# Routing layer one in two passes, the first inside the attention, with the two first weight loads split

## The chip, the cores and the metric

The kernel runs on one core of one Trainium2 chip. The metric is device time in microseconds (us), from the start to the end of one execution.

## What is computed

A causal linear attention with complex decays gives 3072 tokens of 384 values. Two mixture-of-experts layers follow. Each has 8 experts, and each token goes to one of them.

```python
x = attention(q, k, v, a_re, a_im)        # B, H, S, D = 4, 8, 768, 48 -> x: 3072 x 384
for layer in (1, 2):                      # own w_gate, w1, w2; layer 2 adds a bias per modality
    logits = x @ w_gate                   # 384 x 8
    e = argmax(logits); gate = softmax(logits)[e]
    x = gate * (relu(x @ w1[e]) @ w2[e])  # w1: 384 x 1024, w2: 1024 x 384, one pair per expert
```

## The kernel before

All arithmetic is float32. The instructions of each engine stand in the order in which the code writes them, and semaphores set who waits for whom. There are three blocks, with a join of all engines between them.

**The attention** (`attention_stage`) works on 12 tiles of 256 tokens, m = 0 to 11. VectorE does for each tile, in this order: `update(m)` (the running state), `copy_x(m-1, 1)` (the second half of the tile before: 128 tokens and their router logits out of PSUM), four `mask` operations on the scores, and `copy_x(m, 0)`. TensorE does `add_states`, `turn_back(m-1, 1)`, the scores (`score`, two PSUM buffers that `mask` frees), `answer(m, 0)`, `answer(m, 1)` and `turn_back(m, 0)`. For the tiles up to 10, the transposes of the next tile (`turn`) stand between these. The preparation of later tiles (decays, phases, `make_hats`) ends at tile 9, so VectorE has little to do in tiles 9 to 11. SyncE loads inputs and stores `at_x` into `x_dram[0]`.

**The routing of layer one** (`first_route`, tiles named `r_`) is a block of its own. The class `Route` does it on VectorE. `choose` finds the expert of each token by a chain of small operations, each of which waits for the one before (`then`). `gates` makes the softmax value. `spread` ranks the tokens by expert: TensorE counts them with two matmuls (`count_chosen`), a scan adds them up, and each token gets a place. `hots` writes one-hot tiles, and `fill` on TensorE turns them into lists by 24 x 2 matmul instructions. `order` makes the tables of experts, ends and counts, and `lists` copies the lists out of PSUM. Meanwhile SyncE loads the weights of experts 0 and 1, 3.1 MB each, in two transfers (`w1`, `w2`) each.

**The expert block** (`expert_layers`, tiles named `e_`) works through slots of up to 128 tokens that have one expert. Each layer has 31 slots, and those that are not needed are skipped. In slot n TensorE transposes the tokens of slot n+1 (`e_ps_x`), then does 48 matmul instructions with `w1` (`e_ps_h`) and 16 with `w2` (`e_ps_y`). ScalarE copies and applies the relu, VectorE scales by the gate (`e_y`) and in layer one makes the logits of layer two (eight `e_terms` operations). GpSimd issues the indirect transfers: `gather` of slot n+3's tokens (`e_x`), and the scatter of the result of slot n. Four gather buffers and two buffers of weights are there. The list position of an expert selects the buffer (even 0, odd 1), and SyncE loads the next expert into a buffer when the last slot of the one that held it is done.

At the head of the block SyncE issues the router weights of layer two (`e_terms`), the bias, and a transfer of zeros over all of `x_dram[1]` (`e_blank`, 4608 KB). GpSimd issues three gathers, and then waits until the zeros have landed (`blanked`) before it goes on to gather 3 and to the first scatter.

Layer two is routed in two passes already. A hook ahead of slot 24 of layer one routes the tokens of the first 22 slots (`EARLY`): it forms only whole slots of 128 tokens, and what is left over waits for the second pass. The second pass stands in hooks ahead of slots 0, 2 and 5 of layer two, and its result is needed from slot 8 (`WHOLE`) on. Layer two's first eight slots are written out, slot by slot; layer one's first twenty run in a loop (`STATIC`).

The counts of the router for the inputs of the reference are: layer one has 354, 406, 392, 388, 370, 421, 338 and 403 tokens for experts 0 to 7, which is 3, 4, 4, 4, 3, 4, 3 and 4 slots, 29 in all. Layer two uses experts 0, 1 and 6 alone, in 25 slots.

## Time and profile before

| | us |
|---|---|
| median of 3 runs | 976.63 |
| lowest and highest | 975.61, 978.94 |
| the profiled execution, its own time | 971.24 |
| its span | 969.6 |
| TensorE matmul busy (share of the span) | 860.1 (89%) |
| VectorE busy | 434.9 (45%) |
| ScalarE busy | 296.6 (31%) |
| GpSimd busy | 303.6 (31%) |

Times in the trace count from the start of the span. A row of the timeline merges like instructions in a row: its start, how long they took together, and in brackets how long the engine had been idle before and who released it.

### The profile page before, as it was taken

How to read it: one execution, taken by the hardware profiler on the slowest of the kernel's cores; microseconds unless marked ns; L12 is line 12 of the kernel's file. 1: busy time of each engine (PE TensorE's matmuls, PEld its weight loads, DVE VectorE, ACT ScalarE, POOL GpSimd, SP SyncE). 2: the span in 40 equal slices, each digit the busy share in tenths (PEclk: the TensorE clock that was granted, in tenths of full speed). 3: DMA queues.
4: the chain of work that ended last, by engine and by line, in shares of the span. 5: the costliest groups of instructions: out<-in, count | busy, mean ns of one | idle time of the engine just before them, and what ended most of it. 6: DMA issues, size and time to landing. Idle time of an engine off the chain costs nothing.

```text
span 969.6 us, 17506 instructions
## 1 busy us (share of the span) xinstructions
PE 860.1 (89%) x6096; PEld 711.5 (73%) x6097; DVE 434.9 (45%) x1075; ACT 296.6 (31%) x472; POOL 303.6 (31%) x338
## 2 busy tenths in 40 slices
PE   1469999989995389999999999996999999999995
PEld 0248788888895377788778887784888887788773
DVE  7679486785934733344334544864180000000000
ACT  6957696877441011111111111111110111111110
POOL 6564736446100123223222322142102222222221
PEclk9869999998998679999999999998999999999998
DMA  9243554723222773241404414045001141014320
GB/s 285 41 128 98 126 124 115 188 51 82 46 63 49 281 258 129 83 156 41 163 32 154 169 40 161 17 143 210 18 18 51 34 172 41 32 32 170 104 97 22
DMA packets 124704, 102.41 MB, mean 106 GB/s; under 512 B 94892, under 2 KB 114388, under 8 KB 124496
## 3 DMA queue, kind: packets, MB, share of 16 engines
q1 hardware_dynamic: 117392, 80.27, 27.5%
q0 software_dynamic: 7232, 21.05, 6.6%
q8 instruction: 53, 0.87, 0.4%
q14 instruction: 27, 0.22, 0.1%
HBM read 82.42 MB, written 20.05 MB: 106 GB/s over the span
## 4 chain that ended last, share of the span: by engine, by line
PE 62%; issue 1%; DMA 1%; POOL 0%; DVE 0%; ACT 0%; POOLq 0%
PE e_ps_h L1619 30%; PE e_ps_y L1628 29%; PE e_ps_x L1607 2%; PE e_ps_t L945 1%; DMA e_x<-x_dram,e_of 1%; POOL out_dram L1433 0%; DVE e_y L1519 0%; ACT e_x_t L1468 0%; PE e_ps_r L935 0%; PE e_ps_r L936 0%; POOL e_of L1414 0%; POOLq L1344 0%; POOLq L1431 0%; POOLq L1411 0%; POOLq L1417 0%
## 5 line engine op out<-in xcount | busy, mean ns | idle before, releaser
L1619 PE MATMUL e_ps_h<-e_x_t,all_w 128*128 128x128 f32 x2592 | 302.3, 277 | 4.1 <-issue 4.1
L1619 PEld LDWEIGHTS e_ps_h<-e_x_t,all_w 128*128 128x128 f32 x2592 | 297.6, 194 | 4.9 <-issue 4.9
L1628 PE MATMUL e_ps_y<-all_w,e_h 128*128 128x384 f32 x864 | 287.6, 486 | 0.0
L1628 PEld LDWEIGHTS e_ps_y<-all_w,e_h 128*128 128x128 f32 x864 | 160.0, 190 | 100.2
L1519 DVE TENSOR_SCALAR e_y<-e_ps_y,all_t_gate 128x384 f32<-128x384 f32 x54 | 33.4, 618 | 397.3 <-PE e_ps_y L1628 394.3
L1479 ACT ACTIVATE e_h<-e_ps_h 128x512 f32<-128x512 f32 x108 | 64.5, 598 | 241.0 <-PE e_ps_h L1619 241.0
L1468 ACT COPY e_x_t<-e_ps_x 128x384 f32<-128x384 f32 x56 | 26.8, 479 | 308.5 <-PE e_ps_x L1607 308.5
L1525 DVE SCALAR_TENSOR_TENSOR e_terms<-e_y,e_wg 128x384 f32<-128x384 f32 x232 | 113.5, 553 | 1.4
L1433 POOL DMA_INDIRECT x_dram<-e_y,e_to x29 | 34.1, 1175 | 196.0 <-DVE e_y L1519 185.7
L1433 POOL DMA_INDIRECT out_dram<-e_y,e_to x25 | 25.5, 1021 | 196.5 <-DVE e_y L1519 194.8
L1418 POOL DMA_INDIRECT e_x<-x_dram,e_of x59 | 63.2, 1072 | 48.5 <-POOL e_of L1414 48.5
L731 PE MATMUL at_ps_s<-at_q_t,at_k_t 96*128 96x128 f32 x384 | 52.0, 280 | 6.0 <-DVE at_scores L606 3.8
L731 PEld LDWEIGHTS at_ps_s<-at_q_t,at_k_t 96*128 96x128 f32 x384 | 47.3, 194 | 7.9 <-issue 6.6
L1607 PEld LDWEIGHTS e_ps_x<-all_ident,e_x 128*128 128x128 f32 x168 | 22.2, 146 | 32.4 <-issue 15.1
L753 PE MATMUL at_ps_s<-at_tot_l,at_suffix 128*128 128x384 f32 x24 | 13.1, 636 | 36.7 <-POOL at_tot_l L301 36.6
L1607 PE MATMUL e_ps_x<-all_ident,e_x 128*128 128x128 f32 x168 | 29.0, 284 | 15.9 <-DMA e_x<-x_dram,e_of 10.8
L790 PE MATMUL at_ps_y<-at_scores,at_vs 128*64 128x128 f32 x384 | 36.8, 278 | 3.9 <-issue 3.9
L459 ACT COPY at_k_t<-at_ps_t 96x512 f32<-96x512 f32 x48 | 27.9, 581 | 39.6 <-PE at_ps_t L744 39.6
L287 POOL TENSOR_TENSOR at_wb<-at_wb,at_re 128x768 f32<-128x768 f32 x12 | 24.3, 2047 | 46.2 <-ACT at_wb L403 46.2
L719 PE MATMUL at_ps_u<-at_vb,at_k_hat 128*96 128x96 f32 x384 | 37.6, 260 | 0.0
L719 PEld LDWEIGHTS at_ps_u<-at_vb,at_k_hat 128*96 128x96 f32 x384 | 36.5, 176 | 0.0
L301 POOL TENSOR_TENSOR at_tot_l<-at_ls 128x768 f32<-128x768 f32 x12 | 31.4, 2637 | 14.7 <-DVE at_ls L538 14.7
(231 smaller groups left out, 990.9 us busy)
## 6 DMA issues: line engine op xcount, KB each, us to landing
all_w<-in_moe_w_dram SPq DMA_DIRECT2D x26, 1536.0 KB, 10.2
at_re<-in_a_re_dram SPq DMA_DIRECT2D x12, 384.0 KB, 3.9
at_im<-in_a_im_dram SPq DMA_DIRECT2D x12, 384.0 KB, 4.7
at_q<-in_q_dram SPq DMA_DIRECT2D x12, 384.0 KB, 4.9
at_k<-in_k_dram SPq DMA_DIRECT2D x12, 384.0 KB, 5.2
at_vb<-in_v_dram SPq DMA_DIRECT2D x24, 192.0 KB, 3.5
at_vs<-in_v_dram SPq DMA_DIRECT2D x48, 96.0 KB, 3.1
x_dram<-at_x SPq DMA_DIRECT2D x48, 96.0 KB, 2.2
```

Source lines behind the costliest of these rows:

```text
L301: nc.gpsimd.tensor_tensor(tot_l[:, n % 2], both[0], both[1], ALU.add).then_inc(tot_made, 1)
L719: last = nc.tensor.matmul(ps_u[0:R, at:at + R], k_hat[:, r, h, j].rearrange("p z d -> p (z d)"), vb[:, n % 2, :, h, j * D:(j + 1) * D], st ...
L731: last = nc.tensor.matmul(ps_s[i % 2][:, h * P:(h + 1) * P], k_t[:, n % 2, half * HP + h, at], q_t[:, n % 2, half * HP + h, at], start=Tru ...
L790: last = nc.tensor.matmul(ps_y[h % 2 * HALF:(h % 2 + 1) * HALF, pair * P:(pair + 1) * P], vs[:, n % 2, c, h], scores[:, c, h], start=True, ...
L1418: pool.indirect_dma_start(x[L][:, j], None, x_dram[L], bass.IndirectOffsetOnAxis(ap=of[L][:, j:j + 1], axis=0), bounds_check=bound).then_i ...
L1433: pool.indirect_dma_start(x_dram[L + 1], bass.IndirectOffsetOnAxis(ap=to[L][:, j:j + 1], axis=0), y[L][:, j], None, bounds_check=bound, oo ...
L1479: nc.scalar.activation(h[:, b * FB:(b + 1) * FB].rearrange("p c t -> p (c t)"), ps_h[b][:], ACT.Relu).then_inc(h_act, 1)
L1519: nc.vector.tensor_scalar(y[L][:, j], ps_y[j % 2][:, 0:DO], tab(L, n)["gate"][:, bass.ds(n, 1)], None, ALU.mult).then_inc(y_ready, 1)
L1525: last = nc.vector.scalar_tensor_tensor(out=terms[:, k], in0=y[L][:, j], scalar=1.0, in1=wg[:, k], op0=ALU.mult, op1=ALU.mult, accum_out=e ...
L1607: last = nc.tensor.transpose(ps_x[j % 2][:, c * P:(c + 1) * P], x[L][:, j, c * P:(c + 1) * P], const["ident"][:])
L1619: last = nc.tensor.matmul(ps_h[f // FB][:, f % FB * P:(f % FB + 1) * P], w1_sb[:, b, c, f * P:(f + 1) * P], x_t[:, j % 2, c], start=(c == ...
L1628: last = nc.tensor.matmul(ps_y[j % 2][:, 0:DO], h[:, f], w2_sb[:, b, f], start=(f == 0), stop=(f == FC - 1))
```

## The change

- `first_route` is gone. `Route` takes the number of token tiles of each pass (`spans`), and its first pass now stands in the attention, over tiles 0 to 15 of 24 (`SOON` = 16, 2048 tokens). `choose` stands at the end of VectorE's tile 9, `gates`, `spread` and `make_code` at the end of tile 10, `hots` in tile 11 ahead of `copy_x(11, 0)`, `order` behind it, and `lists` behind the last `copy_x`. TensorE has `count_chosen` in tile 10 and `fill` (16 x 2 instructions) at its end.
- The second pass takes what is left and tiles 16 to 23. `choose` stands ahead of slot 0 of layer one, `gates`, `spread`, `hots` and `order` ahead of slot 2, `lists` and the bias of the remaining slots ahead of slot 5; TensorE's `count_chosen` ahead of slot 2 and `fill` (24 x 2) ahead of slot 5. The table of this pass is needed from slot 8 on.
- The first pass forms whole slots only. By the router's counts of the first 2048 tokens these are 1, 2, 2, 2, 1, 2, 1 and 2 for experts 0 to 7: 13 slots. The second pass takes the experts from 7 down to 0, with 2 slots each. That is again 29 slots, but with 16 loads of an expert in layer one where there were 8. These loads have no condition.
- Expert 0 is loaded by ScalarE's queue at the end of tile 9, as are the modality numbers. The weight buffers now lie in the memory of the attention's input ring (`ring`), and the first pass's tiles in `arena`. Expert 1 is loaded by SyncE at the head of the expert block, ahead of `e_terms`, the bias and the zeros.
- The first eight slots of layer one are written out, as layer two's are.

The core of the diff:

```diff
@@ attention_stage, ScalarE, end of tile m
+                    if m == N - 3:
+                        act.wait_ge(cleared, 1)
...
+                            act.dma_start(ids[j * HALF:(j + 1) * HALF], rows[j]).then_inc(ids_loaded, 16)
+                        act.wait_ge(hats, 40)
+                        first_expert(act, 0)
+                        route.exponent(act, 1, 0, route.spans[0])
@@ attention_stage, VectorE
                     each((make_hats,), b[:1])
+                    if m == N - 1:
+                        route.hots(dve, 1)
                     copy_x(m, 0)
                     each((exponents,), a[1:])
+                    if m == N - 3:
+                        clear_arena()
+                        route.prepare(dve, nc.vector)
+                        route.choose(dve, 0, route.spans[0], None, False)
+                    if m == N - 2:
+                        route.gates(dve, 1, 0, route.spans[0])
+                        route.spread(dve, 1, True, 0, *spare)
+                        make_code()
+                route.order(dve, table, 0)
                 copy_x(N - 1, 1)
...
+                route.lists(dve, 1, table, 0, cells, ready)
@@ attention_stage, TensorE
+                    if m == N - 2:
+                        pe.wait_ge(t_free, counts_in + 1)
+                        route.count_chosen(pe, 1, *spare)
                     turn_back(m, 0)
...
                 turn_back(N - 1, 1)
+                pe.wait_ge(t_free, cells_in + 1)
+                route.fill(pe, 1, cells)
@@ expert_layers, constants
+SOON = 16
-    LOADS = (0, 4)
-    STATIC = ((0, 20), (WHOLE, 24))
+    LOADS = (0, 8)
+    STATIC = ((WHOLE, 20), (WHOLE, 24))
@@ expert_layers, SyncE
+                def load_next(L, k, e, held_by):
+                    sp.wait_ge(w_loaded[k % BUFFERS], 32 * (k // BUFFERS + LOADS[L]))
+                    before = sp.value_load(held_by, min_val=0, max_val=NSLOT)
+                    sp.wait_ge(slot_done, count(before - 1 + BASE[L], credit=2))
+                    sp.sem_inc(granted, 1)
+                    load_expert(sp, weights, k % BUFFERS, e, w1s[L], w2s[L])
+
+                load_expert(sp, weights, 1, 1, w1s[0], w2s[0])
                 sp.dma_start(terms[:].rearrange("p e d -> p (e d)"),
...
+                for k in range(2, E):
+                    load_next(0, k, k, tables[0][0]["ends"][0:1, k - 2:k - 1])
+                sp.wait_ge(ready[0], 2)
...
-                for k in range(BUFFERS, E):
-                    load(0, t0, k, t0["ends"][0:1, k - 2:k - 1], 0)
+                for k in range(E, 2 * E):
+                    load_next(0, k, 2 * E - 1 - k, t0["ends"][0:1, k - 2:k - 1])
@@ expert_layers, GpSimd
+                    if (L, n) == (0, WHOLE - AHEAD):
+                        pool.wait_ge(ready[0], 2)
@@ expert_layers, ScalarE
+                    if (L, n) == (0, 1):
+                        first.exponent(act, 2, first.spans[0], first.T)
@@ expert_layers, VectorE
+                    if (L, n) == (0, 0):
+                        first.choose(dve, first.spans[0], first.T, None, True)
+                    if (L, n) == (0, 2):
+                        first.gates(dve, 2, first.spans[0], first.T)
+                        first.spread(dve, 2, False, 1, within(first.T), over_all(first.T))
+                        first.hots(dve, 2)
+                        first.order(dve, tables[0][1], 1)
+                    if (L, n) == (0, 5):
+                        first.lists(dve, 2, tables[0][1], 1, cells, ready[0])
+                        biases(1, slice(WHOLE, NSLOT))
@@ expert_layers, TensorE
+                    if (L, n) == (0, 2):
+                        first.count_chosen(pe, 2, within(first.T), over_all(first.T))
+                    if (L, n) == (0, 5):
+                        first.fill(pe, 2, cells)
```

How this moves the instructions, at three places. First VectorE at the last tile of the attention. `at_mid` is `update(11)`, `at_x` and `all_logit` are a `copy_x`, `at_scores` a `mask`. Before:

```order
L623 TENSOR_TENSOR at_mid<-at_carry,at_ps_u 96x8x48
L643 COPY at_x<-at_ps_n 128x384
L644 TENSOR_REDUCE all_logit<-at_ps_n 128x8
L606 TENSOR_TENSOR at_scores<-at_ps_s,at_causal 128x512 x4
L643 COPY at_x<-at_ps_n 128x384
L644 TENSOR_REDUCE all_logit<-at_ps_n 128x8
L643 COPY at_x<-at_ps_n 128x384
L644 TENSOR_REDUCE all_logit<-at_ps_n 128x8
L699 TENSOR_SCALAR all_token<-all_token 64x24
```

And now, from the end of `make_code` on (all tiles of the first pass are named `all_arena`):

```order
L693 TENSOR_SCALAR all_token<-all_token 64x24
L697 SCALAR_TENSOR_TENSOR all_arena<-all_arena,all_token 128x24
L633 TENSOR_TENSOR at_mid<-at_carry,at_ps_u 96x8x48
L653 COPY at_x<-at_ps_n 128x384
L654 TENSOR_REDUCE all_logit<-at_ps_n 128x8
L616 TENSOR_TENSOR at_scores<-at_ps_s,at_causal 128x512 x4
L1119 TENSOR_TENSOR all_arena<-all_row,all_arena 128x16x32
L1124 TENSOR_TENSOR all_arena<-all_arena 128x16x32
L1127 TENSOR_TENSOR all_arena<-all_arena 128x16x32
L1132 TENSOR_TENSOR all_arena<-all_row,all_arena 128x1024 x2
L653 COPY at_x<-at_ps_n 128x384
L654 TENSOR_REDUCE all_logit<-at_ps_n 128x8
```

The masks of tile 11 now stand behind the whole of `gates`, `spread` and `make_code`, and the five operations of `hots` between the masks and `copy_x(11, 0)`.

TensorE at the end of tile 10 and the start of tile 11, before:

```order
L744 MATMUL at_ps_t<-all_ident,at_k_hat 96x2x64 x4
L744 MATMUL at_ps_t<-all_ident,at_q_hat 96x2x64 x4
L805 MATMUL at_ps_n<-at_spread,at_y_t 128x104 x4
L719 MATMUL at_ps_u<-at_vb,at_k_hat 96x96 x16
L805 MATMUL at_ps_n<-at_spread,at_y_t 128x104 x4
L731 MATMUL at_ps_s<-at_q_t,at_k_t 128x128 x16
```

And now:

```order
L784 MATMUL at_ps_t<-all_ident,at_k_hat 96x2x64 x4
L784 MATMUL at_ps_t<-all_ident,at_q_hat 96x2x64 x4
L997 MATMUL at_ps_t<-all_arena,all_before 128x128
L998 MATMUL at_ps_t<-all_arena,all_ones 128x128
L845 MATMUL at_ps_n<-at_spread,at_y_t 128x104 x4
L759 MATMUL at_ps_u<-at_vb,at_k_hat 96x96 x16
L845 MATMUL at_ps_n<-at_spread,at_y_t 128x104 x4
L771 MATMUL at_ps_s<-at_q_t,at_k_t 128x128 x16
```

The two counting matmuls went ahead of `turn_back(10, 0)`; the scores of tile 11 (x16) still stand in one row.

SyncE from the routing to the head of the expert block, before:

```order
L1184 DMA all_w<-in_moe_w_dram 128x3x1024
L1185 DMA all_w<-in_moe_w_dram 128x8x384
L1184 DMA all_w<-in_moe_w_dram 128x3x1024
L1185 DMA all_w<-in_moe_w_dram 128x8x384
L1206 UNCONDITIONAL_BRANCH
L1364 UNCONDITIONAL_BRANCH
L1376 DMA e_terms<-in_moe_w_gate_dram 128x3072
L1379 DMA e_bias<-in_moe_modality_bias_dram 128x16
L1383 DMA x_dram<-e_blank 3072x1x384
```

And now, from the last stores of the attention on:

```order
L244 DMA x_dram<-at_x 64x384 x10
L204 UNCONDITIONAL_BRANCH
L1391 UNCONDITIONAL_BRANCH
L1245 DMA all_ring<-in_moe_w_dram 128x3x1024
L1246 DMA all_ring<-in_moe_w_dram 128x8x384
L1411 DMA e_terms<-in_moe_w_gate_dram 128x3072
L1414 DMA e_bias<-in_moe_modality_bias_dram 128x16
L1418 DMA x_dram<-e_blank 3072x1x384
```

One expert's two transfers now stand in the expert block, ahead of the three small jobs of its head.

## Rows read from the trace of the kernel before

**Rows 1.** The page, chain of work that ended last, shares by engine
```profile
PE 62%; issue 1%; DMA 1%; POOL 0%; DVE 0%; ACT 0%; POOLq 0%
```

**Rows 2.** Timeline, 310 to 336 us: start, us, engine, line, operation, [idle before]
```profile
310.03 0.26 POOL L913 MEMSET r_going<- 128x192 f32 x1 [62.96 <-POOLq L202]
...
335.13 0.18 DVE L1162 TENSOR_SCALAR all_t_modality<-r_code_i 128x31 int32<-128x31 int32 x1
335.79 0.34 SPq L1376 DMA_DIRECT2D e_terms<-in_moe_w_gate_dram  x1
```

**Rows 3.** Timeline, VectorE in the routing block
```profile
310.56 0.35 DVE L967 TENSOR_REDUCE r_top<-all_logit 128x24 f32<-128x192 f32 x1 [3.43 <-POOL r_going L916]
...
312.87 0.34 DVE L995 TENSOR_REDUCE r_gate<-r_numer 128x24 f32<-128x192 f32 x1
...
319.30 0.19 DVE L1047 CAST r_part<-r_part_i 128x48 f32<-128x48 int32 x1
...
333.75 0.26 DVE L1147 COPY r_sums<-r_ps_t 128x96 f32<-128x96 f32 x1
```

**Rows 4.** Timeline, VectorE and TensorE in tile 11
```profile
293.92 0.55 DVE L623 TENSOR_TENSOR at_mid<-at_carry,at_ps_u 96x384 f32<-96x384 f32 x1 [2.07 <-PE at_ps_u L719]
...
298.52 0.44 PE L790 MATMUL at_ps_y<-at_scores,at_vs 128*64 128x128 f32 x4
```

**Rows 5.** Stretches: PE, PEld, DVE, ACT, POOL busy (x), PEclk, DMA share, GB/s
```profile
296.00:306.00 10.00, 8.43 (x102) 7.64 (x100) 3.15 (x6) 1.17 (x2) 0.00 (x0) 1.00 0.09 21
...
671.00:681.00 10.00, 5.06 (x22) 4.44 (x23) 3.11 (x15) 0.96 (x2) 1.32 (x2) 0.50 0.72 276
```

**Rows 6.** Source line L1192 (the `w2` load), 11 issues, from issue to landing
```profile
DMA to landing us min/median/max: 10.2/11.2/12.8
```

**Rows 7.** Source line L1418 (gathers), 379 to 400 us, beside a weight load
```profile
DMA to landing us min/median/max: 6.5/6.5/6.5
```

**Rows 8.** Source line L1418 (gathers), 440 to 465 us, with no weight load
```profile
DMA to landing us min/median/max: 3.1/3.2/3.2
```

**Rows 9.** The page, transfers by line: KB each, us to landing
```profile
x_dram<-e_blank SPq DMA_DIRECT2D x1, 4608.0 KB, 15.7
e_terms<-in_moe_w_gate_dram SPq DMA_DIRECT2D x1, 1536.0 KB, 6.5
```

**Rows 10.** Timeline, SyncE, the load of expert 2
```profile
380.79 0.43 SPq L1192 DMA_DIRECT2D all_w<-in_moe_w_dram  x1
```

**Rows 11.** Timeline, the first slots of layer one
```profile
339.31 1.05 POOL L1418 DMA_INDIRECT e_x<-x_dram,e_of  x1 [0.82 <-POOL e_of L1414]
...
344.29 0.90 PE L1607 MATMUL e_ps_x<-all_ident,e_x 128*128 128x128 f32 x3 [0.43 <-issue]
...
358.08 0.49 PE L1607 MATMUL e_ps_x<-all_ident,e_x 128*128 128x128 f32 x3
358.40 5.52 PE L1619 MATMUL e_ps_h<-e_x_t,all_w 128*128 128x128 f32 x48
...
359.79 0.40 POOL L1414 COPY e_of<-all_t_of 128x1 int32 x1 [16.49 <-issue]
361.00 1.05 POOL L1418 DMA_INDIRECT e_x<-x_dram,e_of  x1 [0.81 <-POOL e_of L1414]
...
368.93 0.49 PE L1607 MATMUL e_ps_x<-all_ident,e_x 128*128 128x128 f32 x3
```

**Rows 12.** Timeline, the first slots of layer two
```profile
671.86 1.66 PE L1607 MATMUL e_ps_x<-all_ident,e_x 128*128 128x128 f32 x6 [4.72 <-issue]
677.60 7.24 PE L1619 MATMUL e_ps_h<-e_x_t,all_w 128*128 128x128 f32 x48 [4.08 <-issue]
...
701.43 0.22 DVE L995 TENSOR_REDUCE r_gate<-r_numer 128x9 f32<-128x72 f32 x1
...
725.46 1.34 DVE L1519 TENSOR_SCALAR e_y<-e_ps_y,all_t_gate 128x384 f32<-128x384 f32 x2 [0.74 <-DVE all_t_expert L1139]
```

**Rows 13.** The chain in order of time, `fill` of layer two's second pass
```profile
733.62 6.89 PE e_ps_t L945 x62
```

More of the change, by code:

```diff
@@ L1027, in spread @@
[L1027 to L1028 removed]
+            out=upto, in0=self.start[:].unsqueeze(2).to_broadcast([P, E, T]), scalar=float(P),
+            in1=upto, op0=ALU.mult, op1=ALU.add))
+        self.then(dve, nc.vector.tensor_tensor(rank, upto.rearrange("p e t -> p t e"),
+                                               within.rearrange("p (t e) -> p t e", e=E), ALU.add))
@@ L1115, in order @@
+            self.then(dve, nc.vector.tensor_copy(table["list"][:], self.listed[:, g]))
+        upto = E if self.forced and not g else both
+        self.then(dve, nc.vector.tensor_copy(table["ends"][:, 0:upto], self.ends[:, g, 0:upto]))
+        if g:
             self.then(dve, nc.vector.tensor_reduce(self.last[:], self.ends[:, g].rearrange("o (k b) -> o b k", b=2),
```

472 lines of the change are left out of this document (243 added, 229 removed).

## The prediction, made before the changed kernel was run

> **What bounds the kernel now.** I read the page first: nine tenths of the chain that ended last is TensorE where it is named at all, and the rest is hidden by it [rows 1]. So a time counts only where TensorE stands still or gets more to do. Then I read the timeline at the three joints. Between the attention and the expert block TensorE has almost nothing: the routing block runs from 310.03 to the first instruction of the next block at 335.79 us, 25.8 us [rows 2], and VectorE's chain of small operations fills it [rows 3]. In the expert block a slot takes 10.85 us (358.08 to 368.93) without a hole [rows 11]. The reader is to see that the routing block is pure cost, and that the slots have no slack: each thing that is put into them on TensorE, or that comes late for it, counts in full.
>
> **Part 1, the routing block goes: -25.8 us** [rows 2]. What follows is what comes back.
>
> **Part 2, the attention gets longer: +10.4 us.** I follow VectorE tile by tile, with the durations of the old routing block, less about 0.07 us for each wide operation, as it has 16 token tiles now and not 24.
> - End of tile 9: six memsets (about 1.0 us) and `choose` (312.87 - 310.56 = 2.3 us [rows 3], here 2.0). That is 3.1 us in a hole as wide as that at the end of tile 10, 2.07 us [rows 4], so `update(10)` is 1.0 us late and, through the masks, TensorE's scores about 0.75 us.
> - Tile 10: `count_chosen` waits for ScalarE's copy of a transposed tile and adds two matmuls, together 0.75 us ahead of `turn_back(10, 0)`.
> - End of tile 10: `gates` and `spread` (312.87 to 319.49, 6.6 us [rows 3]) and `make_code` (0.45) are 7.0 us in a hole of 2.07 us [rows 4]. Queued behind them on VectorE are `update(11)`, `copy_x(10, 1)` and the masks, and for the masks waits TensorE: two score buffers are filled, then it stands still for about 4 us. I get the first `answer` of tile 11 at 304.4 instead of 298.52 us [rows 4], 5.9 us late with the two shifts above.
> - Tile 11: `hots` (2.05 + 2.2 us) stands where VectorE waited 5 us for `turn_back(11, 0)`: hidden. `order` (2.2) delays only the last `copy_x` and the store. The end is set by TensorE: `turn_back(11, 1)` ends near 312.1, `fill` is 32 instructions at 6.89/62 us [rows 13] = 3.6 us, `lists` is 335.31 - 333.75 = 1.6 us [rows 3], and the join 0.5 us [rows 2]. The expert block starts at 317.8 us. That is 7.8 us after 310.03.
> - The granted clock is 1.00 (2.4 GHz) in this stretch before [rows 5]. TensorE now stands still for 4 us in it. At the head of layer two it stood still for 4.7 and 4.1 us, and the clock was at 0.50 (1.2 GHz) from 671 to 681 us [rows 5, 12]; there the 48 instructions of the first slot took 7.24 us, against 5.52 us at full clock [rows 11, 12]. At half clock about 2.6 us of the tail's matmul time is paid once more. Bounds: 0 if the clock holds, 6 if it stays low through `fill`. I take 2.6.
> - ScalarE issues four transfers at the end of tile 9, about 3 us of its queue. Its next copy is due 3.7 us after `cleared` comes, so I count nothing; without that cover up to 1 us. The stores queue on SyncE behind nothing new.
>
> So the block starts near 320.4 us: 25.8 - 10.4 = **15.4 us gained**.
>
> **Part 3, the head of the expert block: +8.0 us.** SyncE's queue now has 3.1 MB of weights ahead of `e_terms`, the bias and the zeros. Let B be the block's start (335.79 before).
> - Gathers: one that is issued beside a weight load lands after 6.5 us, one without after 3.2 [rows 7, 8]. Gather 1 goes out at B + 3.5 (339.31) and lands at B + 9.9, where TensorE used it at B + 8.5 (344.29) [rows 11]: +1.3 us.
> - The zeros: before, `e_terms` took 6.5 us and the zeros 15.7 [rows 9], and GpSimd, which waits for the zeros, went on at 359.79, B + 24.0, after 16.49 us [rows 11]. Now w1 and w2 land at about B + 11.7 (0.5 + 11.2 [rows 6]), `e_terms` about 4.7 later, the zeros some 13.8 after that: B + 30.2. Gather 3 goes out at B + 32.6 (2.4 us later, as at 361.00 [rows 11]). The load of expert 2 is in flight by then, so it lands after 6.4 us, at B + 39. TensorE wants these tokens at the start of slot 2: before B + 33.1 (368.93 [rows 11]), now B + 34.5. It waits **4.5 us**, with slot 2's own work behind the wait. Bounds: 1.3 if gather 3 lands in 3.2 us, 7 if the zeros are 2.5 us slower.
> - A wait of 4.5 us again drops the clock: +2.2 us, between the 1.7 us of layer two's first slot (7.24 - 5.52) and what the tail takes; 0 if not.
>
> The Trainium skill, "DMA: Bandwidth & Descriptors" (Queues, rings and completion order), says that a DMA engine takes turns between its queues packet by packet. By that a gather beside a load would get half of the engine at once and land some 1 us later than alone, and the wait at slot 2 would be 2 us; the row has 3.3 us, and I go by the row.
>
> **Part 4, sixteen loads instead of eight: +1.8 us.** Where the next expert has two slots (21.7 us), a load that needs 12 us is hidden. Experts 4 and 6 have one slot in the first pass, and the loads of 5 and 7 must fit under it. Such a load lands at 380.79 + 11.2 = 392.0 us [rows 6, 10], and the products that follow one slot would want it at 358.40 + 3 x 10.85 = 390.95 [rows 11]: 1 us late, say 0.9 each. Bounds: 0 (10.2 us [rows 6]) and 2.6 each (12.8 us). The gathers become slower beside the loads (6.5 us), which three slots of lead hide.
>
> **Part 5, TensorE's second pass: +5.5 us.** `fill` with 24 x 2 = 48 instructions at 6.89/62 us [rows 13] is 5.3 us, in the row of the slots, and `count_chosen` 0.2. VectorE's work hides: layer two's same hook took 24.0 us (701.43 to 725.46 [rows 12]) without a hole on TensorE. Here it is shorter: `gates` and `spread` 6.6, `hots` 6.4, `order` 4.8, 17.8 us in all, behind 4.9 us of logits. The scale of slot 2 is then done 24 us after the end of slot 1, and TensorE needs it after 27.4. `choose`, `lists` and the bias fit into the 5 to 6 us that VectorE waits in each slot.
>
> The number of slots stays: whole slots first, the rest rounded up, makes 13 + 16 = 29. Would one more be needed, it would cost 10.85 us.
>
> **The sum:** -15.4 + 8.0 + 1.8 + 5.5 = -0.1 us. On the span of 969.6 that is 969.5, and 971.1 in the profiled execution's own time. The median of the runs is 5.4 us above that one, and I carry that over: 976.5 us. A measurement of this kernel can tell about 0.3% (2.9 us) from no change.
>
> **The rivals.**
> - *The holes are shorter than I think* (faster). The clock may hold through waits of 4 us, and gather 3 may go out beside little traffic. Without both clock terms (-4.8) and with gather 3 in 3.2 us (-3.2) the kernel gets 8 us faster, 968.5. For it: all three terms come from other places of the trace.
> - *The written-out head stalls on code* (slower). Layer two's first slots are written out, and its head has holes of 4.72 and 4.08 us that no semaphore explains [rows 12]; layer one, in a loop, had none of this size. With eight slots written out and a 3 MB load in flight the same holes would add up to 8.8 us, of which the wait for the gathers covers some 2: 7 us, 983.5. It decides if TensorE's first product starts over 3 us after its first transposes. Against it: layer one's block is entered with a wait for its first gather, 3.2 to 6.5 us from issue [rows 7, 8], in which code can come. The Trainium skill, "Runtime: NRT & Kernel Launch" (Instruction fetch mechanics), says that a taken branch out of the fetched window stalls until the page has come. By that rule each written-out slot could stall, but no hole like this stands in layer two's other slots, so I give it only the head.
> - *The tail or the loads are worse* (slower). Half clock through `fill` (+3.4) and loads at 12.8 us (+3.4): 983.
> - *VectorE is late for slot 4* (slower). If its hook takes over 21 us, TensorE waits for the scale of slot 2; at 24 us it would be +3: 979.5.
> - *Only the sizes cancel otherwise*: the sum stays within 2.9 us.
>
> **How the numbers follow.** Forecast, within 0.3%: 0.38. Shorter holes: 0.30. Code at the head 0.14, tail or loads 0.13, VectorE 0.05, together 0.32. The range takes in the bounds of Parts 2 to 4 to both sides, about -9 and +9.5 us: 967.5 to 986. Faster 0.30, same 0.38, slower 0.32.
>
> **What would show it.** The expert block's first transfer should start at 320.4 us (317.8 if the clock holds), the first `answer` of tile 11 near 304.4. GpSimd should stand still until B + 31 and TensorE for 4 to 5 us ahead of slot 2's transposes. The chain should have two waits of about 1 us ahead of slots 8 and 11, and 5.3 us of `e_ps_t` ahead of slot 5. The prediction is wrong if the block starts after 324 us, if slot 2 doesn't wait, or if the slots are not 29.

## The result, and the profile after

The changed kernel takes 965.91 us (median of 4 runs, 960.26 to 966.62), the one before, timed beside it, 976.12 us (974.15 to 978.94). The ratio is 0.9881, 95% interval 0.9836 to 0.9926: faster by 1.2%, some 10 us. I had forecast no change, with a range that began at 967.5 us.

A good third of that came from a place that the prediction does not touch. To see it, the span is cut at five marks that every profile has: the start of `copy_x` of tile 9 (the last of the attention before the first inserted step), GpSimd's first copy in the expert block, the start of slot 2's products with `w2` (`e_ps_y`), the end of layer one, and the start of layer two's first products with `w2`. Each number is a difference of two rows of a timeline (60.4 is 335.90 - 275.52, for instance):

| us | A: to `copy_x(9, 0)` | B: to the block | C: to slot 2 | D: to layer one's end | E: layer two's head | F: to the end |
|---|---|---|---|---|---|---|
| before, profiled | 275.5 | 60.4 | 38.7 | 292.5 | 17.5 | 284.9 |
| before, second profile (e12) | 285.2 | 60.4 | 38.0 | 292.5 | 18.8 | 284.9 |
| the prediction | 275.5 | 45.0 | 46.7 | 299.8 | 17.5 | 284.9 |
| changed, profiled | 280.8 | 44.1 | 42.0 | 299.1 | 13.9 | 284.8 |
| changed, second profile (e1) | 280.7 | 41.3 | 42.3 | 299.2 | 14.3 | 284.9 |

B to F together are 694.1 and 694.6 us before, and 683.9 and 682.0 us in the changed kernel: 10 to 13 us less, which is what the medians show. A moves from one execution to the next, in both kernels, with nothing changed; I come back to it under e12.

The page of the changed kernel, the chain of work that ended last, by engine and its first lines:

```profile
PE 58%; DMA 5%; issue 1%; POOL 1%; POOLq 0%; SPq 0%; DVE 0%
PE e_ps_h L1682 28%; PE e_ps_y L1691 27%; DMA all_ring<-in_moe_w_dram 2%; DMA x_dram<-e_blank 2%; PE e_ps_t L1009 2%; PE e_ps_x L1670 2%; DMA e_x<-x_dram,e_of 1%; POOL e_x L1456 0%; POOL out_dram L1471 0%; POOL e_of L1452 0%; SPq L1245 0%; POOLq L1347 0%; DVE e_y L1561 0%; POOL e_blank L1494 0%; PE e_ps_r L998 0%
```

Where [rows 1] had 1% of DMA it is now 5%: the load of expert 1, the zeros and a gather have come onto the chain.

The attention's end on the timeline of the changed kernel, VectorE (start us, us, engine, line, operation, [idle before]):

```profile
280.79 0.56 DVE L653 COPY at_x<-at_ps_n 128x384 f32<-128x384 f32 x1 [5.57 <-PE at_ps_n L845]
...
284.08 0.54 DVE L633 TENSOR_TENSOR at_mid<-at_carry,at_ps_u 96x384 f32<-96x384 f32 x1
...
297.34 0.56 DVE L653 COPY at_x<-at_ps_n 128x384 f32<-128x384 f32 x1 [7.04 <-PE at_ps_n L845]
...
297.91 0.27 DVE L1058 TENSOR_REDUCE all_arena<-all_arena 128x16 f32<-128x128 f32 x1
...
304.77 0.55 DVE L633 TENSOR_TENSOR at_mid<-at_carry,at_ps_u 96x384 f32<-96x384 f32 x1
```

and TensorE in the same stretch:

```profile
298.39 2.93 PE L759 MATMUL at_ps_u<-at_vb,at_k_hat 128*96 128x96 f32 x32 [1.09 <-issue]
...
306.63 3.75 PE L771 MATMUL at_ps_s<-at_q_t,at_k_t 96*128 96x128 f32 x16 [2.61 <-DVE at_scores L616]
310.32 0.70 PE L830 MATMUL at_ps_y<-at_scores,at_vs 128*64 128x128 f32 x4
...
318.99 3.73 PE L1009 MATMUL at_ps_t<-all_arena 128*128 128x96 f32 x32
```

`gates`, `spread` and `make_code` stand in one row from 297.91 to 304.77, 6.9 us, and `update(11)` behind them; TensorE waits 2.61 us for the masks. The hole of 1.09 us ahead of the states' products (`at_ps_u`), which the profile calls `issue`, is a wait too. TensorE stands there at one instruction that asks for two semaphores, that of the states and that of the `v` values of tile 11. The last of these values lands at 298.30 us and the products start at 298.39. In all eight profiles of the changed kernel and its variants the products start 0.09 us behind that landing. The four transfers of `at_vs` for this tile took 7.9 to 12.3 us from issue to landing, beside expert 0's load; before, without it, they took 3.0 to 3.1 us. No run moves that load, so this is read from the traces and not tested. The first `answer` of tile 11 comes 29.5 us after `copy_x(9, 0)`, where I had worked out 28.9. Stretches of the same trace, with the columns of [rows 5]; the granted clock is 0.50 (1.2 GHz) right behind the wait and 1.00 (2.4 GHz) in the head's slots, among which TensorE waited too:

```profile
306.00:312.00 6.00, 5.37 (x32) 5.17 (x34) 3.31 (x6) 0.00 (x0) 0.00 (x0) 0.50 0.13 33
...
340.00:380.00 40.00, 38.14 (x237) 30.33 (x236) 30.59 (x98) 6.47 (x12) 7.13 (x11) 1.00 0.75 280
```

The head of the expert block, GpSimd and then TensorE (B, the block's first transfer, is at 324.82; in the experiments B is GpSimd's first copy in the block, 0.1 us later):

```profile
354.44 0.18 POOL L1452 COPY e_of<-all_arena 128x1 int32<-128x1 int32 x1 [21.93 <-DMA x_dram<-e_blank]
355.43 1.04 POOL L1456 DMA_INDIRECT e_x<-x_dram,e_of  x1 [0.80 <-POOL e_of L1452]
```

```profile
334.20 0.90 PE L1670 MATMUL e_ps_x<-all_ident,e_x 128*128 128x128 f32 x3 [1.07 <-DMA e_x<-x_dram,e_of]
334.99 7.98 PE L1682 MATMUL e_ps_h<-e_x_t,all_ring 128*128 128x128 f32 x48
...
361.01 0.55 PE L1670 MATMUL e_ps_x<-all_ident,e_x 128*128 128x128 f32 x3 [1.86 <-DMA e_x<-x_dram,e_of]
```

The zeros let GpSimd go on at B + 29.6, gather 3 goes out at B + 30.6 and lands 5.5 us later, and TensorE waits 1.86 us. Then layer one's slots, with `fill` of the second pass and the two late loads:

```profile
393.79 5.49 PE L1009 MATMUL e_ps_t<-e_slot_hot,e_row_hot 128*128 128x96 f32 x48
```

```profile
432.42 5.62 PE L1682 MATMUL e_ps_h<-e_x_t,all_ring 128*128 128x128 f32 x48 [0.27 <-DMA all_ring<-in_moe_w_dram]
465.74 5.62 PE L1682 MATMUL e_ps_h<-e_x_t,all_ring 128*128 128x128 f32 x48 [0.51 <-DMA all_ring<-in_moe_w_dram]
```

The brackets show 0.27 and 0.51 us; counted from the transposes ahead of them, the products start 0.4 and 0.7 us later than in the other slots.

And the head of layer two, whose rows before are [rows 12]:

```profile
670.39 0.52 PE L1670 MATMUL e_ps_x<-all_ident,e_x 128*128 128x128 f32 x3 [4.38 <-issue]
671.34 0.87 PE L1670 MATMUL e_ps_x<-all_ident,e_x 128*128 128x128 f32 x3 [0.43 <-issue]
672.15 2.92 PE L1682 MATMUL e_ps_h<-e_x_t,all_ring 128*128 128x128 f32 x14
675.97 4.06 PE L1682 MATMUL e_ps_h<-e_x_t,all_ring 128*128 128x128 f32 x34 [0.89 <-issue]
```

Before, 4.08 us stood between the first transposes and the first products. Now 0.43 us stands ahead of the second three transposes and 0.89 us after 14 products. Nothing in the change touches layer two.

### The profile page after: what moved, and what is told of

Same layout as the page of the kernel before. It is cut to its first block, busy times and chain, and to the rows that moved or that the text cites. A ratio compares the mean times of both kernels' runs of the same rounds, so it can differ in the third digit from the quotient of the medians.

```text
span 964.7 us, 17453 instructions
## 1 busy us (share of the span) xinstructions
PE 869.9 (90%) x6130; PEld 719.6 (75%) x6131; DVE 448.3 (46%) x1133; ACT 294.9 (31%) x472; POOL 298.4 (31%) x334
## 4 chain that ended last, share of the span: by engine, by line
PE 58%; DMA 5%; issue 1%; POOL 1%; POOLq 0%; SPq 0%; DVE 0%
PE e_ps_h L1682 28%; PE e_ps_y L1691 27%; DMA all_ring<-in_moe_w_dram 2%; DMA x_dram<-e_blank 2%; PE e_ps_t L1009 2%; PE e_ps_x L1670 2%; DMA e_x<-x_dram,e_of 1%; POOL e_x L1456 0%; POOL out_dram L1471 0%; POOL e_of L1452 0%; SPq L1245 0%; POOLq L1347 0%; DVE e_y L1561 0%; POOL e_blank L1494 0%; PE e_ps_r L998 0%
## 5 line engine op out<-in xcount | busy, mean ns | idle before, releaser
L1682 PE MATMUL e_ps_h<-e_x_t,all_ring 128*128 128x128 f32 x2592 | 302.4, 277 | 1.7 <-issue 0.9
L1682 PEld LDWEIGHTS e_ps_h<-e_x_t,all_ring 128*128 128x128 f32 x2592 | 297.3, 194 | 3.0 <-issue 2.9
L1691 PE MATMUL e_ps_y<-all_ring,e_h 128*128 128x384 f32 x864 | 287.6, 486 | 0.0
L1691 PEld LDWEIGHTS e_ps_y<-all_ring,e_h 128*128 128x128 f32 x864 | 160.0, 190 | 100.2
L1561 DVE TENSOR_SCALAR e_y<-e_ps_y,all_t1b_gate 128x384 f32<-128x384 f32 x17 | 10.5, 617 | 174.0 <-PE e_ps_y L1691 174.0
L1561 DVE TENSOR_SCALAR e_y<-e_ps_y,all_t0b_gate 128x384 f32<-128x384 f32 x21 | 13.0, 618 | 110.9 <-PE e_ps_y L1691 109.0
L771 PEld LDWEIGHTS at_ps_s<-at_q_t,at_k_t 96*128 96x128 f32 x384 | 49.4, 202 | 11.2 <-issue 10.2
L793 PE MATMUL at_ps_s<-all_arena,at_suffix 128*128 128x384 f32 x24 | 13.1, 636 | 36.8 <-POOL all_arena L303 36.7
L759 PE MATMUL at_ps_u<-at_vb,at_k_hat 128*96 128x96 f32 x384 | 40.6, 272 | 1.1 <-issue 1.1
L759 PEld LDWEIGHTS at_ps_u<-at_vb,at_k_hat 128*96 128x96 f32 x384 | 39.3, 187 | 1.2 <-issue 1.2
L830 PE MATMUL at_ps_y<-at_scores,at_vs 128*64 128x128 f32 x384 | 37.5, 283 | 2.2 <-issue 2.2
L289 POOL TENSOR_TENSOR all_arena<-all_arena,all_ring 128x768 f32<-128x768 f32 x12 | 24.1, 2024 | 47.7 <-ACT all_arena L405 47.7
```

Source lines behind the costliest of these rows:

```text
L759: last = nc.tensor.matmul(ps_u[0:R, at:at + R], k_hat[:, r, h, j].rearrange("p z d -> p (z d)"), vb[:, n % 2, :, h, j * D:(j + 1) * D], st ...
L771: last = nc.tensor.matmul(ps_s[i % 2][:, h * P:(h + 1) * P], k_t[:, n % 2, half * HP + h, at], q_t[:, n % 2, half * HP + h, at], start=Tru ...
L830: last = nc.tensor.matmul(ps_y[h % 2 * HALF:(h % 2 + 1) * HALF, pair * P:(pair + 1) * P], vs[:, n % 2, c, h], scores[:, c, h], start=True, ...
L1682: last = nc.tensor.matmul(ps_h[f // FB][:, f % FB * P:(f % FB + 1) * P], w1_sb[:, b, c, f * P:(f + 1) * P], x_t[:, j % 2, c], start=(c == ...
L1691: last = nc.tensor.matmul(ps_y[j % 2][:, 0:DO], h[:, f], w2_sb[:, b, f], start=(f == 0), stop=(f == FC - 1))
```

## The experiments

Each ratio is to the kernel before, timed beside the run. It took 977.8 us (17 runs) beside e1 to e4, 974.2 (17) beside e5 to e8 and 977.8 (28) beside e9 to e12. So times of different groups compare by their ratios only.

**e1, the changed kernel again.** No edit.

> The changed kernel once more, unchanged. In its first profiled execution the granted clock was at 0.50 from 244.5 to 251.4 us, in the attention, where nothing is changed, and tile 9 of the attention was 5.3 us later than before. Theory 1 (this moves from one execution to the next): the 0.50 stretch is elsewhere in this profile, copy_x of tile 9 starts near 275.5 us again and not at 280.8, and the ratio stays at 0.988 plus or minus 0.003. Theory 2 (the change causes it, through its new buffers): the stretch stands at the same place and copy_x(9, 0) starts at 280.8 us again. The rest should repeat: from copy_x(9, 0) to the expert block's first transfer 44.0 us, the wait ahead of slot 2's transposes 1.9 us, and the hole ahead of layer two's first products 0.9 us and not 4.1.

965.9 us, ratio 0.9899 (0.9869 to 0.9928). The 0.50 stretch stood at the same place (244.4 to 251.2) and `copy_x(9, 0)` at 280.74, which spoke for theory 2; e12 decided it. B was 41.3 us and not the 44.0 expected, 2.9 us shorter than in the first profile, because the granted clock fell ahead of the wait and not behind it: the states' products took 4.53 instead of 2.93 us, VectorE was busy meanwhile anyway, and the wait that followed was 0.61 instead of 2.61 us. The head's wait was 2.31 us (1.86 in the first profile). At layer two's head the holes were short again: 0.31 us ahead of the products and 0.24 after 14 of them.

**e2, the zeros waited for later.**

```diff
                 route.prepare(pool, nc.gpsimd)
-                pool.wait_ge(blanked, 16)
...
                         gather(L, n + AHEAD, (j + AHEAD) % DEEP)
+                    if isinstance(n, int) and (L, n) == (0, 0):
+                        pool.wait_ge(blanked, 16)
                     pool.wait_ge(scattered[L][j], i * 16)
```

> GpSimd's wait for the zeros moves from ahead of the slots to behind slot 0's gather and ahead of its scatter. Theory (the wait for the zeros is what makes slot 2 late): gather 3 goes out near B + 15 instead of B + 30.6, TensorE's 1.86 us wait ahead of slot 2's transposes is gone, slot 0's scatter still goes out only at B + 30, and the kernel is 2 us faster than the changed one (0.2%). Rival 1 (the gathers themselves are slow beside the loads): a wait of over 1 us stays ahead of slot 2 or moves to slot 3, and no gain. Rival 2 (the scatters, now later than a gather that was ahead of them, hold up VectorE's scale): a new wait at slot 3 or 4, slower by 1 to 3 us.

963.1 us, ratio 0.9854 (0.9828 to 0.9880). C is 39.8 us instead of 42.0 to 42.3. GpSimd and TensorE, from the timeline:

```profile
338.68 1.04 POOL L1456 DMA_INDIRECT e_x<-x_dram,e_of  x1 [0.80 <-POOL e_of L1452]
358.57 0.59 POOL L1467 COPY e_to<-all_arena 128x1 int32<-128x1 int32 x1 [18.85 <-DMA x_dram<-e_blank]
```

```profile
363.49 0.49 PE L1671 MATMUL e_ps_x<-all_ident,e_x 128*128 128x128 f32 x3
```

Gather 3 goes out at B + 9.3 (I had expected B + 15), the 18.85 us for the zeros follow it, and slot 2's transposes wait for nothing. No new wait stands at slots 3 to 5. The theory holds; the rivals fall. The median is 2.8 us under that of e1, but the intervals overlap: it is the stretch C that shows the gain.

**e3, counts early.**

```diff
                         mask(m, 1, half)
+                    if m == N - 2:
+                        route.gates(dve, 1, 0, route.spans[0])
+                        route.spread(dve, 1, True, 0, *spare)
+                        dve.sem_inc(s_free, 1)
+                        make_code()
                     each((exponents,), a[:1])
...
                             turns(m, 2 * c + half, 2 * c + half + 1)
+                    if m == N - 2:
+                        after(pe, s_free, counts_in - 1)
+                        route.count_chosen(pe, 1, *spare, s_full)
                     answer(m, 0)
```

> The count matmuls of the routing's first pass go into the row of score buffers, right behind tile 10's scores, and gates, spread and make_code into the 7.0 us in which VectorE waited for turn_back(10, 0); nothing is left out. Theory (in the changed kernel the 6.8 us of gates, spread and make_code at the end of tile 10 make TensorE wait, and the wait lowers the clock): the 2.61 us wait ahead of tile 11's second scores is gone, the granted clock stays at 1.00 from 296 to 318 us of the old times, the stretch from copy_x(9, 0) to the block's first transfer shrinks from 44.0 to 37.5 us (2.6 of wait, 1.1 of the hole ahead of add_states, 2.8 of clock), and the kernel is 6 us faster than the changed one (0.6%). Rival 1 (the clock falls there anyway, because the scores of the last tile leave TensorE idle between them): only 2.6 us, 0.3%. Rival 2 (fill waits for hots instead, the end of the tail being VectorE's): under 2 us.

964.2 us, ratio 0.9876 (0.9847 to 0.9905); B is 38.6 us, 5.5 and 2.7 us under the two profiles of the changed kernel. TensorE:

```profile
293.16 2.93 PE L762 MATMUL at_ps_u<-at_vb,at_k_hat 128*96 128x96 f32 x32 [1.54 <-issue]
...
296.82 3.97 PE L774 MATMUL at_ps_s<-at_q_t,at_k_t 96*128 96x128 f32 x32
```

The wait is gone and the scores run as before. The hole ahead of the states' products stays (1.54 us, again until `v` lands), so B misses the expected 37.5 by 1.1. The medians can't tell e3 from the changed kernel, as A varies by more than that.

**e4, the kernel before with expert 1's load at the head.**

```diff
-            for e in range(2):
-                load_expert(sp, weights, e, e, w1_1, w2_1)
+            load_expert(sp, weights, 0, 0, w1_1, w2_1)
...
+                load_expert(sp, weights, 1, 1, w1s[0], w2s[0])
                 sp.dma_start(terms[:].rearrange("p e d -> p (e d)"),
```

> The kernel before, with one edit: the load of expert 1's weights goes from the routing block to the head of the expert block, ahead of e_terms, the bias and the zeros, as in the changed kernel. Theory (the head costs 3.2 us, as the changed kernel's trace has it): the second transposes start 0.9 us later after the block's start, GpSimd goes on at B + 29.6 instead of B + 24.0, gather 3 lands 5.5 us after its issue, TensorE waits 1.9 us ahead of slot 2, and the kernel is 3.2 us slower than the one before (0.3%). Rival (the prediction's sizes): zeros at B + 30.2, gather 3 out at B + 32.6, a wait of 4.5 us and then a lower clock, 8 us (0.8%). Third: with expert 0's load still in the short routing block, and weights in other buffers, nothing to be seen: under 1 us.

978.4 us, ratio 1.0007 (0.9985 to 1.0030). C is 40.5, 1.8 and 2.5 us over the two profiles of the kernel before; the medians show no difference, where 3.2 us was expected. GpSimd goes on at B + 30.1, but gather 3 lands in 3.1 us, since no other load is in flight yet (the next is issued at B + 46), and slot 2 is only 0.25 us late; the wait for gather 1 is 1.78 us, where 0.43 stood [rows 11]. So of the head's cost the load itself makes rather more than half. The expected 1.9 us at slot 2 needs the load of expert 2 beside it as well.

**e5, e6, more code ahead of the block.** An unused semaphore is incremented 64 or 160 times.

```diff
                 pe.sem_inc(slot_done, 2)
+                for _ in range(64):
+                    pe.sem_inc(padded, 1)
```

> The kernel before, with 64 increments of an unused semaphore on TensorE ahead of the expert block's first transposes, where TensorE waits 10.8 us for the first gather anyway: the code behind them is 64 instructions further on, nothing else differs. Theory (the 4.08 us hole between layer two's first transposes and its first products is a fetch of code, and where it falls depends on the place of the code): the hole changes by over 1 us or moves in between the products, as in the changed kernel (0.9 us there); the rest of the expert block keeps its times. Rival (the hole comes from what the block waits for, tables or data): 4.1 us again at the same place.

> The same with 160 increments. Theory: again another hole at the head of layer two than 4.08 us, and another one than with 64; among none, 64 and 160 there are at least two sizes that differ by over 1 us. Rival: 4.1 us in all three.

e5: 977.9 us, ratio 1.0045 (1.0014 to 1.0075); e6: 992.8 us, 1.0194 (1.0155 to 1.0233). The heads of layer two, TensorE, first with 64 and then with 160:

```profile
675.16 1.71 PE L1610 MATMUL e_ps_x<-all_ident,e_x 128*128 128x128 f32 x6 [4.61 <-issue]
680.97 6.97 PE L1622 MATMUL e_ps_h<-e_x_t,all_w 128*128 128x128 f32 x48 [4.10 <-issue]
```

```profile
694.98 1.66 PE L1610 MATMUL e_ps_x<-all_ident,e_x 128*128 128x128 f32 x6 [4.29 <-issue]
697.17 8.54 PE L1622 MATMUL e_ps_h<-e_x_t,all_w 128*128 128x128 f32 x48 [0.53 <-ACT e_x_t L1469]
```

A shift of 64 leaves the hole at 4.10 us, so e5 alone looks like the rival; one of 160 closes it. The edit adds no wait or transfer, it moves the code and delays the block. That speaks for the place of the code; e9 and e10 try it in other ways.

The traces name the instruction. Between the transposes and the products TensorE's queue has one conditional branch, that of `pe.If(e & 1)`, which picks the buffer of weights for the slot. Its record by source line in the kernel before, in e10 (below), in the changed kernel and in e6, durations in ns:

```profile
L1638 PEldq COMPARE_BRANCH  x1: 3869/3869/3869, 673.4 to 673.4; - x1
L1704 PEldq COMPARE_BRANCH  x1: 3848/3848/3848, 681.7 to 681.7; - x1
L1701 PEldq COMPARE_BRANCH  x1: 248/248/248, 671.6 to 671.6; - x1
L1641 PEldq COMPARE_BRANCH  x1: 243/243/243, 696.6 to 696.6; - x1
```

This branch takes 3.85 to 3.94 us in the five profiles with the long hole (before, e4, e5, e10, e12) and 0.25 us in e1 and e9 too. While each of the five long ones lasts, one transfer of the kind `instruction`, 16 KB, is made (before: from 674.95 to 675.87 us, 1.7 us ahead of the first product); during none of the short ones is there one. So the hole is a fetch of code at a branch, and the theory holds. But the edit costs more than I took it for: the block's first transposes start at B + 10.2 with 64 and B + 25.1 with 160, that is 0.16 us for each increment counted from the block's start, where I had counted on the wait of 7.2 us to hide them.

**e7, half loads.**

```diff
-                    load_expert(sp, weights, k % BUFFERS, e, w1s[L], w2s[L])
+                    part = F // 2 if k in (5, 7) else F
...
```

> The changed kernel, but the loads of experts 5 and 7 in the first pass bring half of each weight matrix (so those slots multiply partly with the weights of an earlier expert; the work on TensorE is the same). Theory (a whole load is 0.4 to 0.7 us late for the expert behind a single slot): the waits ahead of the products of slots 8 and 11 are gone, 1.1 us in all, and slot 3's to layer one's last product takes 298.0 us instead of 299.1. Rival (the waits there are for something else, the gathers): both stay.

959.5 us, ratio 0.9852 (0.9814 to 0.9891). D is 297.8 instead of 299.1: both waits are gone, 1.3 us. The same products as at 432.42 above:

```profile
425.14 0.49 PE L1676 MATMUL e_ps_x<-all_ident,e_x 128*128 128x128 f32 x3
425.47 5.52 PE L1688 MATMUL e_ps_h<-e_x_t,all_ring 128*128 128x128 f32 x48
```

**e8, both edits of e2 and e3.**

> The changed kernel with both edits: the zeros waited for behind gather 3, and counts, gates, spread and make_code inside tile 10. Theory (the two gains add up, being at different places): from copy_x(9, 0) to the block 38.6 us instead of 41.3 to 44.1, from there to the products of slot 2 39.8 instead of 42.0, the rest the same; 5 to 8 us under the changed kernel, a ratio of 0.981 to the kernel before. Rival (the shorter tail brings the block's transfers closer to the weights' load, and the head takes it back): the head is 42 us again and the sum gains under 4 us.

961.2 us, ratio 0.9861 (0.9828 to 0.9894). C is 40.1, as expected. B is 40.4 and not 38.6: without a wait for the masks the clock fell all the same, behind the hole of 1.69 us ahead of the states' products, which took 4.53 us. Granted clock in that stretch of e8:

```profile
300.00:304.00 4.00, 3.93 (x27) 3.96 (x28) 0.00 (x0) 0.00 (x0) 0.00 (x0) 0.57 0.22 54
```

Adding up B and C, it is 5.7 and 3.1 us ahead of the first and second profile of the changed kernel. Its ratio is the lower one, but the intervals overlap, and the expected 0.981 lies outside its own.

**e9, the kernel before with written-out slots.**

```diff
-    STATIC = ((0, 20), (WHOLE, 24))
+    STATIC = ((WHOLE, 20), (WHOLE, 24))
```

> The kernel before, with one edit: layer one's first eight slots written out instead of looped, as in the changed kernel, with nothing else of it (no second pass, eight loads). Theory (the changed kernel's shorter hole at the head of layer two comes from its code standing elsewhere): the 4.08 us hole ahead of layer two's first products has another size or place than in the kernel before, between 0 and 5 us, and the eight slots themselves take 10.85 us each. Rival 1, the prediction's (written-out slots stall at the head of layer one, 7 us): the products of slot 0 start over 3 us after the first transposes. Rival 2 (the shorter hole comes from the loads or the second pass): 4.1 us again.

972.3 us, ratio 0.9946 (0.9924 to 0.9967): this line alone, in the kernel before, is worth 5 us. E is 13.4 instead of 17.5 and 18.8 us. Layer one's head and layer two's, TensorE:

```profile
351.30 1.85 PE L1607 MATMUL e_ps_x<-all_ident,e_x 128*128 128x128 f32 x6 [11.71 <-DMA e_x<-x_dram,e_of]
353.56 6.96 PE L1619 MATMUL e_ps_h<-e_x_t,all_w 128*128 128x128 f32 x48 [0.40 <-issue]
...
678.94 1.64 PE L1607 MATMUL e_ps_x<-all_ident,e_x 128*128 128x128 f32 x6 [4.36 <-issue]
681.06 7.04 PE L1619 MATMUL e_ps_h<-e_x_t,all_w 128*128 128x128 f32 x48 [0.47 <-issue]
```

0.47 us where 4.08 stood. In layer one's head a hole of 0.40 us appears, but the products start 2.3 us after the first transposes (353.56 - 351.30), as before (345.20 - 342.96 = 2.2): my rival of written-out code that stalls there falls.

**e10, the changed kernel with 128 increments.**

> The changed kernel with 128 increments of an unused semaphore on TensorE ahead of the expert block's first transposes. In the kernel before, 160 of them made the block's first transposes 18 us later and 64 made them 3 us later, since the code behind them was not there. Theory (a fetch of code at the head of the block is held up by the transfers issued there, and whether one falls there depends on the place of the code): the first transposes or the first products are late by 3 to 20 us, or, where no fetch falls in the head, by under 1 us; the hole at layer two's head changes from 0.9 us. Rival (the 18 us were the work of the increments themselves): late by about 128/160 of 18.6 us, 15 us, and 64 increments would have cost 7 us, not 3.

979.2 us, ratio 1.0028 (1.0009 to 1.0046), 13 us slower than the changed kernel. C is 52.3 us, and D and E are 1.3 and 3.1 us longer than in its first profile (the wait for the first of the two late loads is 1.68 us here).

```profile
342.93 0.87 PE L1673 MATMUL e_ps_x<-all_ident,e_x 128*128 128x128 f32 x3 [22.14 <-issue]
...
685.80 7.03 PE L1685 MATMUL e_ps_h<-e_x_t,all_ring 128*128 128x128 f32 x48 [3.85 <-issue]
```

The first transposes come 19.9 us after the block's start, again 0.16 us for each increment. So the rival is right about layer one's head: that is the increments' own work, and the theory, a fetch that the transfers hold up there, falls. (The rival's figures were off, since the first 7.2 us hide.) At layer two's head 3.85 us stand again, in the branch, with written-out slots and all: the written-out form does not close the hole, its place does.

**e11, gates later.** `gates` and `make_code` are moved to ahead of `hots` in tile 11.

> The changed kernel with gates and make_code moved from the end of tile 10 to ahead of hots in tile 11 (spread uses another scratch buffer for it): 1.25 us less in the row that delays update(11). Theory (TensorE waits for the masks behind that row): its wait ahead of the second scores of tile 11 is 1.25 us shorter, 1.4 us where the hole ahead of add_states is 1.1, and from copy_x(9, 0) to the block 1.3 us less at the same granted clock (42.8 where the clock is low as in the changed kernel's first profile, 40.0 where as in its second). Rival (fill then waits for hots): nothing gained.

964.2 us, ratio 0.9885 (0.9847 to 0.9923). TensorE:

```profile
297.36 4.53 PE L759 MATMUL at_ps_u<-at_vb,at_k_hat 128*96 128x96 f32 x32 [2.46 <-issue]
...
302.62 3.98 PE L771 MATMUL at_ps_s<-at_q_t,at_k_t 96*128 96x128 f32 x32
```

B is 42.0, between the two profiles of the changed kernel. The wait for the masks is gone, but the hole ahead of the states' products is 2.46 us here, as `v` lands that late (`at_vs`: 11.0 to 13.1 us from issue). Inconclusive: what the shorter row gives, that wait takes.

**e12, the kernel before again.**

> The kernel before, unchanged, for a second profiled execution. Theory (the attention's time moves with the granted clock from one execution to the next, in both kernels): copy_x(9, 0) starts elsewhere than at 275.5 us in half of such executions (280 to 285), and from there on every stretch repeats within 0.3 us: 60.4 us to the block, 38.7 to slot 2's second products, 292.5 to the end of layer one, 17.5 to layer two's first second products. Rival (the profiled execution of before was typical, and the changed kernel's attention is 5 us slower): 275.5 us again.

978.1 us, ratio 1.0001 (0.9973 to 1.0029).

```profile
285.21 0.56 DVE L643 COPY at_x<-at_ps_n 128x384 f32<-128x384 f32 x1 [5.57 <-PE at_ps_n L805]
```

The same program has `copy_x(9, 0)` at 275.5 in one execution and at 285.2 in the other. Granted clock in the first profile of before, here and in the changed kernel's first profile:

```profile
244.00:252.00 8.00, 7.49 (x56) 6.70 (x57) 6.22 (x12) 1.53 (x3) 3.00 (x7) 1.00 0.10 25
```

```profile
249.00:255.00 6.00, 4.73 (x8) 2.61 (x9) 3.17 (x5) 0.00 (x0) 1.76 (x6) 0.50 0.01 3
```

```profile
244.00:252.00 8.00, 6.20 (x12) 3.51 (x13) 3.70 (x5) 0.00 (x0) 2.30 (x6) 0.57 0.01 2
```

The low clock is not where the difference begins. VectorE, first profile of before and here:

```profile
240.32 4.13 DVE L562 TENSOR_TENSOR at_tot_t<-at_im 128x384 f32<-128x384 f32 x2 [4.08 <-ACT at_im L444]
```

```profile
244.56 6.13 DVE L562 TENSOR_TENSOR at_tot_t<-at_im 128x384 f32<-128x384 f32 x2 [3.94 <-ACT at_im L444]
```

The same two operations take 4.1 us in one and 6.1 in the other, where the first of them ends only behind the last wide operation of GpSimd beside them (249.8 us). TensorE waits 0.33 us for them in the one and 3.79 in the other, and the clock falls towards the end of that longer wait. They take 4.1 us in before, e3, e5, e7 and e11 (A from 275.5 to 278.4) and 6.1 us in the nine others (A from 280.7 to 285.3). Some 5 of the 10 us follow from this; the rest stands further ahead. Why the two operations take the one time or the other was not tested.

Over all profiles A lies between 275.5 and 285.3: 281.0 on average in the six with the attention of before, 280.1 in the eight with that of after. Both times occur with either attention, so e1's theory 2 falls: within this scatter the change does not slow A. B, D and F repeat within 0.1 us in the kernel before; C differs by 0.7 and E by 1.3 us with the granted clock, mostly in one row of products that took 7.87 and 7.02 us (C) and 7.24 and 8.35 us (E), more than the 0.3 expected.

## Why the prediction was wrong, step by step

- **Part 1** held, and **Part 2** but for its wait and one term. They gave a block start 15.4 us nearer to `copy_x(9, 0)`; the two profiles have 16.3 and 19.1. The row of VectorE and `fill` (3.73 us for 3.6) came as worked out, and TensorE waited behind the row. Of the 2.6 us for the clock the first profile has 2.9 (3.75 instead of 1.97 us for the second scores, and 3.84 instead of 2.72 from the first `answer` to the second), the second 1.6, most of it hidden by VectorE's row. The wait for the masks was 2.61 and not about 4 us. Another 1.1 to 1.5 us stand further ahead, before the states' products, where `v` of tile 11 lands late. I had put the load of expert 0 at nothing there. The sign "the block starts after 324 us" came true by the letter (324.8 us), but 5.3 us of that are A's.
- **Part 3** is the first step that failed: 8.0 us forecast, 3.3 and 3.6 measured (4.0 and 4.3 against the second profile of before). Gather 1 cost 0.9 (1.3 forecast), and the zeros came within 0.6 us of the forecast. Two terms were mis-sized. I let 2.4 us pass from GpSimd's going on to gather 3, though the rows that I cited show 1.2 (361.00 - 359.79 [rows 11]); it was 1.0. And the gather landed after 5.5, not 6.4 us. So the wait was 1.86 instead of 4.5 us. The third term, 2.2 us for the clock, did not occur: the granted clock was 1.00 from 340 to 380 us.
- The Trainium skill, "DMA: Bandwidth & Descriptors" (Queues, rings and completion order), says that a DMA engine takes turns between its queues, and by that I had a wait of 2 us. The wait agrees, its reason does not: this would have had the gather land 1 us later than alone (3.2 us [rows 8]), and it was 2.3 us later, nearer to the row that I went by.
- **Part 4** was 1.1 to 1.3 us (1.8 forecast), two waits of 0.4 and 0.7 us ahead of slots 8 and 11; e7 shows that they are the loads'. **Part 5** was 5.4 us for 5.5, with VectorE's work hidden and 29 slots. 
- **What no part had** is layer two's head: E is 3.2 and 3.7 us under the 17.5 that I left standing. B to F missed the forecast by 10.1 us in the first profile: 4.7 in Part 3, 3.7 here, 0.9 in Part 2, 0.7 in Parts 4 and 5. Without the part at layer two's head the median would be near 969.6 us (an estimate, 965.9 + 3.7), inside the range. The second step that failed is the list of what the change moves: it moves code. I had the 4.08 us hole before me as a hole without a semaphore [rows 12], and took it for a rival on layer one only. With e5, e6, e9 and e10 it is shown to depend on the place of the code: 4.1 us (before, and 64 further on), 0.5 (160 further on), 0.5 (slots written out), 0.9 (changed), 3.9 (changed, 128 further on).
- The Trainium skill, "Runtime: NRT & Kernel Launch" (Instruction fetch mechanics), says that code comes in blocks of 16 KB, the next one fetched ahead, and that a taken branch to a block that isn't there stalls until it is. By that the hole is there or not according to where the products' code lies between two blocks. The traces agree: the hole is one branch of 3.85 to 3.94 us with a 16 KB transfer of instructions in it, or one of 0.25 us without.
- Of the rivals, *the holes are shorter* came nearest (968.5 us), but only by some of its conditions: the clock held in the head, not in the tail, and gather 3 took 5.5 and not 3.2 us. What lies below it is layer two's head, which it does not name.
- Carrying 5.4 us from the profiled execution to the median came out right by luck: the profile of before had the shortest A of all, which I did not know.

## What to carry to other kernels

A change that adds or removes code moves all that stands behind it, so a hole marked "issue" ahead of an engine's first work in a new stage is a term of its own, which can vanish or appear by 4 us; ask for it at every stage's head, not only at the one that is changed. `issue` is no cause: here it stood once for a branch of 3.9 us, and once for an instruction that waited for two semaphores, one of them a transfer's; the engine's own instructions in the hole tell which. To compare two kernels whose runs scatter by 5 us, cut the spans at common marks and compare the pieces: here A varied by 10 us in the same program, while B, D and F repeated within 0.1 us in the kernel before. And a wait for a transfer belongs behind all that doesn't need it: moving one such wait past one gather took the stall away (e2). A big load that is issued early is not free either: the small ones beside it land later.

## What the runs showed of the hardware

- A conditional branch on TensorE's queue took 0.25 us, or 3.85 to 3.94 us where a 16 KB transfer of instructions ran meanwhile, in the same place of the program.
- An increment of a semaphore on TensorE took 0.16 us each (64, 128 and 160 of them: 10.2, 19.9 and 25.1 us).
- The four `at_vs` transfers of a tile, 96 KB each, took 3.0 to 3.1 us to land alone and 7.9 to 12.3 us beside a 3.1 MB load on another queue.
- The same two VectorE operations took 4.1 or 6.1 us beside the same work on GpSimd, in one program from one execution to the next.
- Behind the hole ahead of the states' products the granted clock was at the lower level in e1, e8 and e11 (holes of 1.48, 1.69 and 2.46 us; the products took 4.53 instead of 2.93 us) and at the upper one in e3 and e7 (1.54 and 1.62 us). The waits of 1.86 and 2.31 us in the head did not lower it. I can't say from these holes when it falls.
- A gather took 3.1 us beside no weight load and 5.5 beside one, at the same place of the program (e4 and the changed kernel).
